# Seven half products for a and b of the first mixture, in a float32 kernel of attention and two mixtures

## The chip, the cores and the metric

The kernel runs on one core of a Trainium2 chip. The time is the device time of one execution in microseconds (us). The kernel before takes 1160.54 us, the median of three runs (1160.22 to 1160.78). The engines are PE (matrix products, weight loads listed as PEld), DVE (vector), ACT (activation), POOL, and SP, which here only issues DMAs.

## The reference

All data is float32; 4 batches, 8 heads, 576 rows, head width 64. With x of 2304 tokens by 512:

```python
q_s = softmax(q, over the head's 64)          # exp(q - max), divided by its sum + 1e-9
k_s = softmax(k, over the 576 rows)
x   = q_s @ (k_s^T @ v)                       # -> (2304, 512)
a, b = x @ w1, x @ w2                         # each 512 -> 1024
x   = (a * b @ w3) @ w_out                    # -> (2304, 512)   "first mixture"
p   = probs / (sum(probs) + 1e-9)
out = sum over 4 experts e: p[:, e] * (relu(x @ w1[e]) @ w2[e])   # 512 -> 1024 -> 512
```

## The kernel before

Every float32 operand of a large product is split into a rounded part "hi" and a remainder "lo", and the product is three matmuls: hi by hi, hi by lo, lo by hi (`three`, L1013 to L1017). ACT or POOL copies the hi part, DVE or POOL subtracts to make the lo part.

The 2304 tokens are six blocks of 384 (`TB`), or three pairs of blocks. The kernel has three stretches. In the **attention** stretch the work on k, q and v is interleaved, by an order written out by hand on each engine, with W = w3 @ w_out (`w_part`, L1020; eight row blocks `m`), so that the first mixture is a * b @ W. `kv(b)` sums over the rows of batch b, `kv_scale(b)` (L713, DVE) divides by the sum that `key_sum(b)` (L706) made, `query_transpose(i)` brings block i's queries under PE, and `attend(i, j)` (L1077) writes x of block i.

In the **first mixture** the loop runs over the blocks i and inside it over the eight column blocks m of 128 (`mlp_ab`, L1092): 24 matmuls of 384 columns give a and b of one (i, m). ACT copies a (L483), DVE multiplies (L738), ACT and DVE split the result into `g` (L487, L742), and when all eight are there, `mlp_y` (L1104) makes 96 matmuls for y of that block, summed in four PSUM banks over all m. That makes 6 x (8 x 24 + 96) = 1728 matmuls of 384 columns.

The **experts** already use seven half products: per group of 256 hidden columns (16 groups) and per pair of blocks (a "unit", 48 of them) the 2 x 2 block product (256 hidden by 512, 512 by 768 tokens) takes seven products of half size in place of eight (Strassen's way in Winograd's form). A `product` (L1218) is 6 matmuls of 384 columns. The weight forms `uf` (three quarters of the weight and four sums S1 to S4) are made by POOL (L366 to L382); the token forms are three quarters of y and four differences T1 to T4, made once per pair by DVE and ACT (`t_first`, `t_second`, `t_third`, `t_lo`, L855 to L888). Then 36 matmuls of 512 columns (`project`, L1226) take the hidden values to the output, and DVE adds them onto `acc` (L976). T1 of the last pair is made from y of the last block, so it waits for the end of the first mixture.

All stretches are ordered by semaphores between the engines; every engine goes through its own list in order.

## Time and profile before

| | |
|---|---|
| time, median of 3 | 1160.54 us |
| profiled execution: time, and its span in the trace | 1160.11 us, 1158.1 us |
| PE busy, matmuls | 1139.9 us (98%), 6304 |
| DVE busy | 586.5 us (51%) |
| ACT busy | 289.9 us (25%) |
| POOL busy | 285.3 us (25%) |
| granted PE clock over the span | 0.997 |

The span is from the first to the last instruction; some 2.0 us of the execution's time lie around it. A matmul's duration in the trace overlaps with the next one's, so what one costs on PE is read from start to start. Idle time of an engine that is not the bottleneck costs nothing.

### The profile page before, as it was taken

What the parts mean: (1) busy time and instruction counts of PE and PEld (TensorE: products, weight loads), DVE (VectorE), ACT (ScalarE), POOL (GpSimd) and SP (SyncE); (2) the same over time, 40 slices, a digit from 0 to 9 for tenths busy, and PEclk for the clock granted to TensorE, in tenths of its full rate; (3) what the DMA queues carried; (4) which work ended last, traced back from release to release, by engine and by line L of the source; (5) the groups of instructions that cost most, each with busy time, mean ns of one, the idle gap of its engine ahead of it and who ended that gap; (6) DMA issues with size and microseconds to landing.
All of it is one profiled execution on the core that took longest, in us unless ns stands there. A gap on an engine that the chain in (4) does not pass through costs nothing.

```text
span 1158.1 us, 16259 instructions
## 1 busy us (share of the span) xinstructions
PE 1139.9 (98%) x6304; PEld 1047.9 (90%) x6304; DVE 586.5 (51%) x878; ACT 289.9 (25%) x588; POOL 285.3 (25%) x350
## 2 busy tenths in 40 slices
PE   9999999999999899999999999999999999999998
PEld 7778999999999888989999989999998999999997
DVE  6974321212212965555555555555555555555555
ACT  5664221212212332112222111222221112222111
POOL 1574000000004024132242231322422314224210
PEclk9999999999999999999999999999999999999999
DMA  9741100000001000010010000100100001001012
...
DMA packets 12590, 46.58 MB, mean 40 GB/s; under 512 B 1552, under 2 KB 1552, under 8 KB 11536
## 3 DMA queue, kind: packets, MB, share of 16 engines
q1 hardware_dynamic: 12560, 46.18, 11.2%
...
q14 instruction: 11, 0.09, 0.0%
...
## 4 chain that ended last, share of the span: by engine, by line
PE 93%; DVE 4%; ACT 1%; issue 1%; DVEq 0%; ACTq 0%
PE b_ring L1016 9%; PE b_ring L1017 9%; PE b_ring L1015 9%; PE b_w L1015 7%; PE b_w L1017 7%; PE b_w L1016 7%; PE b_kv L1017 5%; PE b_kv L1016 5%; PE b_kv L1015 5%; PE b_w3t L1015 5%; PE b_w3t L1017 5%; PE b_w3t L1016 5%; PE b_kmax L1015 4%; PE b_kmax L1017 4%; PE b_kmax L1016 4%
## 5 line engine op out<-in xcount | busy, mean ns | idle before, releaser
L976 DVE SCALAR_TENSOR_TENSOR acc<-b_ring,pg,acc 128x512 f32<-128x512 f32 x180 | 135.1, 751 | 109.5 <-PE b_ring L1017 109.5
L1016 PE MATMUL b_ring<-u,hT 128*128 128x512 f32 x384 | 149.7, 390 | 0.0
L1017 PE MATMUL b_ring<-u,hT 128*128 128x512 f32 x384 | 149.6, 390 | 0.0
L1015 PE MATMUL b_ring<-u,hT 128*128 128x512 f32 x384 | 149.4, 389 | 0.0
L595 ACT ACTIVATE hT<-b_w 128x384 fp32r<-128x384 f32 x72 | 35.4, 492 | 449.6 <-DVE b_w L954 445.4
L380 POOL TENSOR_SCALAR uf<-stage 128x256 fp32r<-128x256 f32 x48 | 19.6, 408 | 332.3 <-PE b_w L1017 216.7
L976 DVE SCALAR_TENSOR_TENSOR acc<-b_kv,pg,acc 128x512 f32<-128x512 f32 x90 | 67.6, 751 | 60.0 <-PE b_kv L1017 59.9
L1016 PEld LDWEIGHTS b_ring<-u,hT 128*128 128x128 f32 x384 | 72.1, 188 | 15.6
L1015 PEld LDWEIGHTS b_ring<-u,hT 128*128 128x128 f32 x384 | 72.1, 188 | 15.4
L1017 PEld LDWEIGHTS b_ring<-u,hT 128*128 128x128 f32 x384 | 72.1, 188 | 15.1
L1017 PE MATMUL b_kv<-u,hT 128*128 128x512 f32 x192 | 75.5, 393 | 0.0
L1016 PE MATMUL b_kv<-u,hT 128*128 128x512 f32 x192 | 75.3, 392 | 0.0
L1015 PE MATMUL b_kv<-u,hT 128*128 128x512 f32 x192 | 74.8, 390 | 0.2 <-issue 0.2
L369 POOL TENSOR_TENSOR sums<-stage 128x256 f32<-128x256 f32 x16 | 11.8, 739 | 252.8 <-PE b_kmax L1017 252.8
L1015 PE MATMUL b_w<-xy_hi,w 128*128 (+1 forms) x192 | 64.4, 336 | 0.0
L1017 PE MATMUL b_w<-xy_hi,w 128*128 (+1 forms) x192 | 64.2, 334 | 0.0
L1015 PE MATMUL b_kmax<-xy_hi,uf 128*128 128x384 f32 x192 | 64.2, 334 | 0.0
L1016 PE MATMUL b_w<-xy_lo,w 128*128 (+1 forms) x192 | 64.2, 334 | 0.0
L1017 PE MATMUL b_kmax<-xy_hi,uf 128*128 128x384 f32 x192 | 64.1, 334 | 0.0
L1016 PE MATMUL b_kmax<-xy_lo,uf 128*128 128x384 f32 x192 | 64.1, 334 | 0.0
L1015 PE MATMUL b_w3t<-tx,uf 128*128 128x384 f32 x144 | 49.1, 341 | 6.2 <-ACT snap L598 6.0
L936 DVE SCALAR_TENSOR_TENSOR hT<-b_w,hT 128x384 fp32r<-128x384 f32 x72 | 40.2, 558 | 29.4 <-ACT hT L595 27.0
...
## 6 DMA issues: line engine op xcount, KB each, us to landing
stage<-in_exp_w SPq DMA_DIRECT2D x32, 512.0 KB, 3.2
...
stage<-in_moe_w3t SPq DMA_DIRECT2D x8, 512.0 KB, 5.7
...
stage<-in_moe_w SPq DMA_DIRECT2D x8, 512.0 KB, 3.6
wraw<-in_moe_w_out SPq DMA_DIRECT2D x4, 512.0 KB, 6.4
```

The costliest lines, as they stand in the source:

```text
L369: nc.gpsimd.tensor_tensor(sums[:, 0], rA21, rA22, ALU.add).then_inc(pool_sum, 1)
L380: nc.gpsimd.tensor_scalar(uf[:, form, HI], of, 1.0, 0.0, ALU.mult, ALU.add).then_inc(pool_hi, 1)
L595: nc.scalar.activation(hT[:, HI, j, th, :], ps[:, 0:TB], ACT.Relu).then_inc(hi_done[blk], 1)
L936: nc.vector.scalar_tensor_tensor(hT[:, LO, j, th, :], ps[:, 0:TB], 0.0, hT[:, HI, j, th, :].bitcast(F32), ALU.max, ALU.subtract).then_inc( ...
L976: nc.vector.scalar_tensor_tensor(acc[:, tile, :], O_BANK[t % TT], scale, acc[:, tile, :], ALU.mult, ALU.add).then_inc(acc_added, 1)
L1015: nc.tensor.matmul(ps, w_hi_, x_hi_, start=start, stop=False, skip_group_check=onto)
L1016: nc.tensor.matmul(ps, w_hi_, x_lo_, start=False, stop=False, skip_group_check=onto)
L1017: return nc.tensor.matmul(ps, w_lo_, x_hi_, start=False, stop=stop, skip_group_check=onto)
```

## The change

The first mixture now goes the experts' way. The weight is a column block m of w1 and w2 above one another (a and b) by two halves of the 512; the other operand is two halves of the 512 by the two blocks of a pair. A **unit** n is a pair (m, pair), 24 of them: seven half products (42 matmuls) and, in `mix_out`, 8 tiles of 3 matmuls that take g of this m through W. The quarters of the result are a and b of the two blocks: DVE forms a (`a_first`, `a_second`), multiplies (`gate`) and splits (`gate_lo`). The columns m are outside and the pairs inside, so y can't be summed in PSUM over m any more: DVE adds each tile onto `whole` in SBUF (`mix_add`), which held x and holds y after the last m. The last two columns are taken pair by pair, (6,0), (7,0), (6,1), (7,1), (6,2), (7,2), with the forms of both in SBUF (`uf`, `uf_last`), so that y of pair 0 is complete four units before the end.

Weights: in place of ACT, DVE and POOL splitting w1 and w2 once per column block for all blocks (L332, L334, L478, L730), POOL makes seven forms per column (`weight_sums`, `weight_form`), and the splits of W's rows are POOL's too (`mix_rows`).

Tokens: x is copied to SBUF by ACT alone. For the three pairs of x, and again for the three pairs of y, seven forms are made: DVE the differences (`t_form`, 768 elements a partition), ACT all hi parts (`form_hi`), DVE the lo parts of T1 to T4 and POOL those of B11, B21, B22 (`form_lo`). The forms of pair 0 lie where w_out lay, so they wait for the last product of W.

On PE a slot goes: A11 of unit n, A22 and S4 of unit n-1, S2 and A12 of unit n, `mix_out` of unit n-1, S1 and S3 of unit n. The first product for the experts takes the place of the next unit's at the end, and the attention's last parts stand between the products of unit 0. The experts' own slots are as before. The queries', keys', values' and W's work is the same, in another order.

The core of the diff (indentation reduced):

```diff
+UNITS = [(m, pb) for m in range(KF - 2) for pb in range(NPB)]
+UNITS += [(m, pb) for pb in range(NPB) for m in (KF - 2, KF - 1)]
...
+xf = [at(f"xf{i}", [P, 7, 2, 2, TB], F32R, FORMS + i * 43008) for i in range(NPB)]
...
+whole = [at(f"whole{i}", [P, 2, KD, TB], F32, ACC + i * 12288) for i in range(NPB)]
...
+PLACE = {B11: (0, 0), B21: (0, 1), B22: (1, 1)}
...
+        engine.wait_ge(x_ready, NB * PAIRS)
...
+        of = sums[:, SUM_OF[form]] if form in SUM_OF else WHOLE_OF[form]
+        to = uf_of(m)
+        if m == KF - 1:
+            pool.wait_ge(w_split, KF - 2)
+        elif m:
+            pool.wait_ge(prod[form], users_of(m - 2 if m == KF else m - 1))
+        nc.gpsimd.tensor_scalar(to[:, form, HI], of, 1.0, 0.0, ALU.mult, ALU.add).then_inc(pool_hi, 1)
+        pool.wait_ge(pool_hi, m * 7 + MADE.index(form) + 1)
+        nc.gpsimd.tensor_tensor(to[:, form, LO], of, to[:, form, HI].bitcast(F32), ALU.subtract).then_inc(form_ready[form], 1)
+    def mix_rows(m):
...
+        if m == KF - 1:
+            pool.wait_ge(w_split, KF - 1)
+        elif m:
+            pool.wait_ge(mix_ready, MIX_TILES * users_of(m - 1))
+        nc.gpsimd.tensor_scalar(hi, w_raw[:, m, :], 1.0, 0.0, ALU.mult, ALU.add).then_inc(w_hi, 1)
+        pool.wait_ge(w_hi, m + 1)
+        nc.gpsimd.tensor_tensor(lo, w_raw[:, m, :], hi.bitcast(F32), ALU.subtract).then_inc(w_split, 1)
...
+    query_norm(4)
+    weight_form(0, S3)
+    weight_form(0, A22)
+    weight_form(0, S4)
+    query_norm(5)
+    form_lo(0, B11)
+    form_lo(0, B21)
+    form_lo(0, B22)
+    form_lo(1, B11)
+    form_lo(1, B21)
+    form_lo(1, B22)
...
+    weight_sums(KF - 2)
+    for form in MADE:
+        weight_form(KF - 2, form)
+    weight_sums(KF - 1)
+    weight_form(KF - 1, A11)
+    weight_form(KF - 1, S2)
+    mix_rows(KF - 2)
+    for form in (A12, S1, S3, A22, S4):
+        weight_form(KF - 1, form)
+    mix_rows(KF - 1)
+    weight_sums(KF)
+    form_lo(3, B11)
+    form_lo(3, B21)
+    form_lo(3, B22)
+    form_lo(4, B11)
...
+    def form_hi(u, form):
...
+        if form >= T1:
+            act.wait_ge(t_raw[form - T1], u + 1)
+        elif u < NPB:
+            room_for_x_forms(act, pb)
+            act.wait_ge(x_copied, 2 * PAIRS * (pb + 1))
+        else:
+            act.wait_ge(prod[USER[form]], LAST[pb] + 1)
+            act.wait_ge(mix_added, MIX_TILES * (LAST[pb] + 1))
+        nc.scalar.activation(xf[pb][:, form, HI], of_form(pb, form), ACT.Copy).then_inc(f_hi[form], 1)
...
+    w_rows(7)
+    form_hi(0, B11)
+    form_hi(0, B21)
+    form_hi(0, B22)
+    q_transposed(4, 0, 4)
+    form_hi(0, T1)
+    x_part(4, 0, 2)
+    snap_p1(0)
+    form_hi(0, T2)
+    x_part(4, 2, 4)
+    q_transposed(5, 0, 4)
+    form_hi(0, T3)
+    snap_p6(0)
+    x_part(5, 0, 2)
+    form_hi(0, T4)
+    x_part(5, 2, 4)
+    form_hi(1, B11)
+    form_hi(1, B21)
+    snap_p7(0)
...
+    mix_begin(NM - 3)
+    form_hi(3, B11)
+    mix_end(NM - 3)
+    form_hi(3, T1)
...
-    def x_part(i, c0, c1):
-        for c in range(c0, c1):
-            dve.wait_ge(x_hi, PAIRS * i + c + 1)
-            nc.vector.tensor_tensor(xy[LO][:, i, c, :], x_bank(i, c)[:, 0:TB], xy[HI][:, i, c, :].bitcast(F32),
-                                    ALU.subtract).then_inc(x_split, 1)
...
-    def gate(i, m):
-        b_bank = bank[2 * (m % 2) + 1][:, 0:TB]
-        dve.wait_ge(a_copied, i * KF + (m + 1))
-        nc.vector.tensor_tensor(b_bank, b_bank, a_sb[:, m % 2, :], ALU.mult).then_inc(gated, 1)
...
+    def t_form(u, form):
...
+            nc.vector.tensor_tensor(to, quarter(pb, 1, 0), quarter(pb, 0, 0), ALU.subtract).then_inc(t_raw[0], 1)
+        elif form == T2:
+            dve.wait_ge(t_raw[0], u + 1)
+            nc.vector.tensor_tensor(to, quarter(pb, 1, 1), xf_raw[pb][:, T1, LO], ALU.subtract).then_inc(t_raw[1], 1)
+        elif form == T3:
+            nc.vector.tensor_tensor(to, quarter(pb, 1, 1), quarter(pb, 1, 0), ALU.subtract).then_inc(t_raw[2], 1)
...
+            nc.vector.tensor_tensor(to, quarter(pb, 0, 1), xf_raw[pb][:, T2, LO], ALU.subtract).then_inc(t_raw[3], 1)
+    def form_lo(u, form):
+        pb = u % NPB
...
+        dve.wait_ge(f_hi[form], u + 1)
+        nc.vector.tensor_tensor(xf[pb][:, form, LO], of_form(pb, form), xf[pb][:, form, HI].bitcast(F32),
+                                ALU.subtract).then_inc(f_ready[form], 1)
...
+    def a_first(n):
+        dve.wait_ge(snapped[0], n + 1)
+        dve.wait_ge(prod[A12], n + 1)
...
+        nc.vector.tensor_tensor(a_sb[:, 0, :], Y_BANK[:, 0:TB], snap[:, 0, :], ALU.add).then_inc(c11_ready, 1)
...
+    def mix_add(n, t0, t1):
...
+        for t in range(t0, t1):
+            half, d = t // KD, t % KD
+            dve.wait_ge(mix_ready, MIX_TILES * n + t + 1)
+            to, ps = whole[pb][:, half, d, :], O_BANK[t % TT][:, 0:TB]
+            if m:
+                nc.vector.tensor_tensor(to, ps, to, ALU.add).then_inc(mix_added, 1)
+            else:
+                nc.vector.tensor_copy(to, ps).then_inc(mix_added, 1)
+    def mix_slot(n, ahead=True):
+        c22_part(n)
+        gate(n - 1, 0)
+        a_second(n - 1)
+        gate(n - 1, 1)
+        gate_lo(n - 1, 0)
+        gate_lo(n - 1, 1)
+        if ahead:
+            a_first(n)
+        mix_add(n - 1, 0, MIX_TILES)
...
+    query_sum(5)
+    t_form(0, T1)
+    t_form(0, T2)
+    t_form(0, T3)
+    key_sum(3)
+    kv_scale(3)
+    t_form(0, T4)
+    t_form(1, T1)
+    t_form(1, T2)
+    form_lo(0, T1)
+    t_form(1, T3)
+    form_lo(0, T2)
+    t_form(1, T4)
+    form_lo(0, T3)
+    a_first(0)
+    t_form(2, T1)
+    form_lo(0, T4)
+    t_form(2, T2)
+    t_form(2, T3)
+    c22_part(1)
+    t_form(2, T4)
...
+    gate(0, 1)
+    form_lo(1, T3)
+    gate_lo(0, 1)
+    mix_add(0, 0, 8)
...
+    t_form(3, T1)
+    t_form(3, T2)
+    mix_slot(NM - 3)
+    t_form(3, T3)
+    t_form(3, T4)
+    form_lo(3, T2)
+    mix_slot(NM - 2)
...
-    def mlp_ab(i, m):
...
-        for ab in range(2):
-            for c in range(KD):
-                last = three(bank[2 * (m % 2) + ab][:, 0:TB], w12[m][:, HI, ab, c, :], w12[m][:, LO, ab, c, :],
-                             xy[HI][:, i, c, :], xy[LO][:, i, c, :], c == 0, c == KD - 1)
-        last.then_inc(ab_ready, 1)
-    def mlp_y(i):
-        for c in range(KF):
-            pe.wait_ge(g_split, i * KF + (c + 1))
-            for d in range(KD):
-                last = three(bank[4 + d][:, 0:TB], wf[HI][:, c, d * P:(d + 1) * P], wf[LO][:, c, d * P:(d + 1) * P],
-                             g[:, c, HI, :], g[:, c, LO, :], c == 0, c == KF - 1)
-                if c == KF - 1:
-                    last.then_inc(y_ready, 1)
...
+    def product(weights, form, of, pb, ps, start):
+        for k in range(2):
+            last = three(ps[:, 0:TB], weights[:, form, HI, k, :], weights[:, form, LO, k, :], xf[pb][:, of, HI, k, :],
+                         xf[pb][:, of, LO, k, :], start and k == 0, k == 1, not start)
+        last.then_inc(prod[form], 1)
...
+    def mix_out(n, t0, t1):
...
+        for t in range(t0, t1):
+            half, d = t // KD, t % KD
...
+            if t % KD == 0:
+                pe.wait_ge(g_lo, 2 * n + half + 1)
+            if MIX_TILES * n + t >= TT:
+                pe.wait_ge(mix_added, MIX_TILES * n + t + 1 - TT)
+            elif t == 0:
+                pe.wait_ge(x_copied, NB * PAIRS)
+            three(O_BANK[t % TT][:, 0:TB], hi[:, d * P:(d + 1) * P], lo[:, d * P:(d + 1) * P],
+                  g[:, HI, half, :], g[:, LO, half, :], True, True).then_inc(mix_ready, 1)
+    def mix_slot(n):
+        mix_a11(n)
+        mix_a22(n - 1)
+        mix_s4(n - 1)
+        mix_s2(n)
+        mix_a12(n)
+        mix_out(n - 1, 0, MIX_TILES)
+        mix_s1(n)
+        mix_s3(n)
...
-    mlp_ab(0, 0)
-    attend(4, 0)
-    for n in (B * CHUNKS - 2, B * CHUNKS - 1):
-        pe.wait_ge(*kx_evicted(n))
-    mlp_ab(0, 1)
-    attend(4, 1)
-    query_transpose(5, 0, 1)
...
+    w_part(7, 2, 4)
+    kv(3, 0, 4)
+    query_transpose(4, 0, 4)
+    attend(4, 0)
+    mix_a11(0)
+    attend(4, 1)
+    query_transpose(5, 0, 4)
+    mix_s2(0)
+    attend(5, 0)
+    mix_a12(0)
+    attend(5, 1)
+    mix_s1(0)
+    mix_s3(0)
+    mix_a11(1)
+    mix_a22(0)
...
+    for n in range(3, NM):
+        mix_slot(n)
...
+    mix_out(NM - 1, 0, MIX_TILES)
```

## Rows read from the trace of the kernel before

**Rows 1.** Stretches: us; busy us (instructions) of each engine; clock, DMA share, GB/s.

```profile
0.00:100.00 100.00, 92.09 (x813) 74.50 (x813) 78.02 (x90) 60.34 (x108) 47.38 (x26) 1.00 0.63 228
...
260.00:300.00 40.00, 40.00 (x232) 40.00 (x231) 7.93 (x15) 7.33 (x16) 0.00 (x0) 1.00 0.00 0
```

**Rows 2.** Timeline of PE, first mixture: start, us, instruction (columns stay so below).

```profile
250.08 0.33 PE L1015 MATMUL b_w3t<-xy_hi,w 128*128 x1
...
254.24 0.33 PE L1015 MATMUL b_w<-xy_hi,w 128*128 x1
```

**Rows 3.** Timeline of PE where the first mixture ends; brackets: idle before, releaser.

```profile
400.71 0.34 PE L1017 MATMUL b_w3t<-xy_hi,uf 128*128 128x384 f32 x1
406.28 0.66 PE L1015 MATMUL b_w3t<-tx,uf 128*128 128x384 f32 x1 [5.24 <-ACT snap L598]
...
409.62 0.42 PE L1016 MATMUL b_w<-xy_lo,uf 128*128 128x384 f32 x1
...
414.07 0.45 PE L1015 MATMUL b_w3t<-tx,uf 128*128 128x384 f32 x1 [0.74 <-ACT snap L598]
```

**Rows 4.** Groups: operation, count, busy us, mean ns, idle before.

```profile
L1060 PE MATMUL b_kv<-vb,kx 128*64 128x64 f32 x320 | 10.6, 224 | 3.2 <-issue 3.2
...
L954 DVE TENSOR_TENSOR b_w<-b_w,snap 128x384 f32<-128x384 f32 x48 | 27.2, 567 | 18.0 <-PE b_w L1017 18.0
...
L858 DVE TENSOR_TENSOR tx_raw<-xy_hi,xy_lo 128x768 f32<-128x768 f32 x8 | 7.4, 950 | 0.0
...
L598 ACT ACTIVATE snap<-b_w 128x384 f32<-128x384 f32 x72 | 35.3, 491 | 34.6 <-PE b_w L1017 34.6
...
L586 ACT ACTIVATE tx<-tx_raw 128x768 fp32r<-128x768 f32 x9 | 7.3, 838 | 3.9 <-DVE tx_raw L880 2.0 <-DVE tx_raw L873 1.9
...
L382 POOL TENSOR_TENSOR uf<-sums,uf 128x256 fp32r<-128x256 f32 x64 | 47.4, 740 | 5.3
L390 POOL TENSOR_TENSOR u<-stage,u 128x1024 fp32r<-128x1024 f32 x16 | 38.3, 2395 | 1.3
...
L380 POOL TENSOR_SCALAR uf<-stage 128x256 fp32r<-128x256 f32 x48 | 19.6, 408 | 332.3 <-PE b_w L1017 216.7 <-PE b_w3t L1017 115.6
...
L387 POOL TENSOR_SCALAR u<-stage 128x1024 fp32r<-128x1024 f32 x16 | 16.9, 1058 | 117.7 <-PE b_ring L1017 117.7
...
L403 POOL TENSOR_TENSOR tx_raw<-xy_hi,xy_lo 128x768 f32<-128x768 f32 x1 | 1.9, 1915 | 26.5 <-PE b_ring L1017 26.5
```

**Rows 5.** Timeline of DVE: two that follow one another without a wait.

```profile
116.91 0.55 DVE L725 TENSOR_TENSOR xy_lo<-b_kv,xy_hi 128x384 fp32r<-128x384 f32 x1
117.38 0.55 DVE L742 TENSOR_TENSOR g<-b_kmax,g 128x384 fp32r<-128x384 f32 x1
```

**Rows 6.** Timeline of ACT: two such, merged.

```profile
93.30 0.87 ACT L461 ACTIVATE qT<-b_ring 128x384 f32<-128x384 f32 x2
```

**Rows 7.** Timeline: a product's last matmul, and DVE's operation on it.

```profile
613.39 0.34 PE L1017 MATMUL b_w<-xy_hi,uf 128*128 128x384 f32 x1
...
613.84 0.57 DVE L954 TENSOR_TENSOR b_w<-b_w,snap 128x384 f32<-128x384 f32 x1 [0.27 <-PE b_w L1017]
```

**Rows 8.** Timeline of DVE and POOL, operands in SBUF.

```profile
29.24 2.76 POOL L326 TENSOR_TENSOR qb<-qb,qrec 128x1536 f32<-128x1536 f32 x1 [4.74 <-DVE qrec L704]
30.69 2.39 DVE L658 TENSOR_TENSOR w3t_lo<-stage,w3t_hi 128x1024 fp32r<-128x1024 f32 x1
31.96 3.75 POOL L319 TENSOR_TENSOR qb<-qb,qmax 128x1536 f32<-128x1536 f32 x1
...
33.00 2.73 DVE L709 TENSOR_SCALAR rden<-dens 128x4 f32<-128x4 f32 x1
```

**Rows 9.** Timeline of DVE and POOL, DVE's first operand in PSUM.

```profile
99.58 2.38 POOL L334 TENSOR_TENSOR w<-stage,w 128x1024 fp32r<-128x1024 f32 x1
...
99.79 0.57 DVE L738 TENSOR_TENSOR b_w<-b_w,a_sb 128x384 f32<-128x384 f32 x1 [4.42 <-ACT a_sb L483]
```

**Rows 10.** DMA issues: count, KB each, us to landing.

```profile
stage<-in_exp_w SPq DMA_DIRECT2D x32, 512.0 KB, 3.2
```

More of the change, by code:

```diff
@@ L404, in _ @@
-            pool.wait_ge(t4_last, 1)
-            pool.wait_ge(t_raw, 4 * last + 2)
-            nc.gpsimd.tensor_tensor(raw_form(last, T4), spare(last, T4), raw_form(last, T2), ALU.subtract).then_inc(t4_last, 1)
+            form_lo(0, B11)
[4 more added lines that the diff above has]
+            form_lo(1, B22)
+            form_lo(2, B11)
+            form_lo(2, B21)
+            form_lo(2, B22)
+            for m in range(1, KF - 2):
+                weight_sums(m)
+                for form in MADE:
+                    weight_form(m, form)
+                mix_rows(m)
@@ L407, in _ @@
+            weight_form(KF, A11)
+            weight_form(KF, S2)
+            form_lo(4, B21)
+            weight_form(KF, A12)
+            form_lo(4, B22)
+            weight_form(KF, S1)
+            weight_form(KF, S3)
+            weight_form(KF, A22)
+            weight_form(KF, S4)
+            pool.wait_ge(mix_ready, MIX_TILES * NM)
+            u2_rows(0)
+            form_lo(5, B11)
+            form_lo(5, B21)
+            form_lo(5, B22)
             for gi in range(1, NG):
-                weight_sums(gi)
@@ new lines, in _ @@
+            gate_hi(1, 1)
+            for n in range(3, NM - 3):
+                mix_begin(n)
+                mix_end(n)
+            mix_begin(NM - 3)
+            form_hi(3, B11)
+            mix_end(NM - 3)
+            form_hi(3, T1)
+            form_hi(3, T2)
+            form_hi(3, B21)
+            mix_begin(NM - 2)
+            form_hi(3, B22)
+            mix_end(NM - 2)
+            form_hi(3, T3)
+            form_hi(3, T4)
+            mix_begin(NM - 1)
+            form_hi(4, B11)
@@ L979, in begin_c @@
-            def begin_c(n):
-                c11_part(n + 1)
-                relu_lo(B11, 0, 0, Y_BANK, n + 1)
-            begin_c(0)
-            finish_c(1, 1)
-            for form in (T1, T2, T3):
-                t_lo(NPB - 1, form)
-            add_out(1, 0, 0, True)
+            mix_add(0, 0, 8)
+            a_first(1)
+            form_lo(1, T4)
+            form_lo(2, T1)
+            c22_part(2)
+            form_lo(2, T2)
+            gate(1, 0)
+            a_second(1)
+            gate(1, 1)
@@ new lines, in _ @@
+            gate_lo(1, 0)
+            form_lo(2, T3)
+            mix_add(1, 0, 2)
+            gate_lo(1, 1)
+            mix_add(1, 2, 8)
+            a_first(2)
+            form_lo(2, T4)
+            for n in range(3, NM - 3):
+                mix_slot(n)
+                if n == 4:
+                    shares()
+            t_form(3, T1)
[5 more added lines that the diff above has]
+            mix_slot(NM - 2)
@@ new lines, in mix_operands, with mix_a11 @@
+            def mix_operands(n, form, of):
+                m, pb = UNITS[n]
+                if n == FIRST[m]:
+                    pe.wait_ge(form_ready[form], m + 1)
+                if m == 0:
+                    pe.wait_ge(f_ready[of], pb + 1)
+            def mix_a11(n):
+                m, pb = UNITS[n]
+                mix_operands(n, A11, B11)
+                if n == 0:
+                    pe.wait_ge(w_copied, KF)
+                product(uf_of(m), A11, B11, pb, X_BANK[n % 2], True)
@@ new lines, in _ @@
+            for n in range(3, NM):
+                mix_slot(n)
+            operands(0, 0, A11, B11)
+            product(uf, A11, B11, 0, X_BANK[0], True)
+            mix_a22(NM - 1)
+            mix_s4(NM - 1)
+            operands(0, 0, S2, T2)
+            pe.wait_ge(snapped[0], NM + 1)
+            product(uf, S2, T2, 0, X_BANK[0], False)
+            operands(0, 0, A12, B21)
+            pe.wait_ge(c11_ready, NM)
+            product(uf, A12, B21, 0, Y_BANK, True)
+            mix_out(NM - 1, 0, MIX_TILES)
```

1153 lines of the change are left out of this document (545 added, 608 removed).

## The prediction

> **What bounds the kernel now.** I read the stretches first. PE is busy in all of 260 to 300 us and in 92.1 of the first 100, at the full clock, while DVE has 8 of those 40 us and POOL none [rows 1]. So the kernel is as long as PE's list, plus the places where PE stands still. In the first mixture 24 matmuls of 384 columns start in 4.16 us: 0.1733 us each [rows 2]. The one large stop is where the mixture ends: PE's last matmul there starts at 400.71, the next at 406.28 after 5.24 us idle, since T1 of the last pair is made only then. From 406.28 to 409.62 the 10 starts take 3.34 us, not 1.73, 0.32 us each for most, which is the lower of the clock's two levels (1.2 GHz, not 2.4) after the stop; and 0.74 us go at 414.07, where ACT is still making forms [rows 3]. The groups [rows 4] then give each operation's duration.
>
> **What goes.** a and b take 6 x 8 x 24 = 1152 matmuls now and 24 units x 42 = 1008 then; W's part is 576 both times. 144 x 0.1733 = 25.0 us less on PE, which nothing hides [rows 2]. The stop where the mixture ends goes too, if y of pair 0 is complete four units early and its forms are made beside the last units: 5.24 + (3.34 - 1.73) + 0.74 = 7.6 us [rows 3]. Together -32.6.
> The Trainium skill (TensorE: Matmul & The Clock Gate, Back-to-back issue gap) has columns divided by 2.4 plus about 2.5 ns, so 162.5 ns for 384 columns. The rows show 173, so the trace differs; by the page the saving would be 144 x 0.1625 = 23.4 us, and I go by the trace.
>
> **A slot in the steady state.** 66 matmuls are 11.44 us; a product is 1.04, a tile of mix_out 0.52. Count from the start of A11(n). DVE's list is 15 operations of 384 elements, 0.57 us each [rows 4]; when nothing is waited for, the next starts 0.47 after the last [rows 5], so 7 to 8.5 us of 11.44: it fits, but the order matters. ACT's next copy of 0.49 starts 0.38 after the last (0.87 for two) [rows 6]. A result is there 0.45 us after its last matmul's start, 613.39 to 613.84, that is 0.28 behind the product's place on PE [rows 7]; I take that for ACT too. S2(n) ends at 4.16; ACT's snapshot 4.44 to 4.93; hi of the second half of g 4.82 to 5.31 (its gate was done at 4.6, behind A22(n-1), S4(n-1) and a_second); DVE's gate_lo at 5.34, a_first at 5.81, first mix_add 6.28 to 6.85. PE began mix_out at 5.20 (the first half of g was ready near 5.1) and wants the first of three banks back for its fourth tile at 6.76: it waits till about 6.9. From there DVE's 0.47 per tile is under PE's 0.52. So 0.14 a slot for some 20 slots: **+3**. The lower bound is 0. The upper: if an addition that waits for PE goes on at 0.59 (its 0.57 and a hand-over) and not 0.47, the eighth tile waits for the fifth addition, until 6.28 + 5 x 0.59 = 9.2, where PE wanted 8.84, and each restart costs some 0.1: 0.5 to 0.8 a slot, up to +16 to 19.
>
> **The start of the mixture.** This is the dear part. DVE's differences and its lo parts read two operands in SBUF, 768 elements, 0.95 us each [rows 4]; next start 0.87 (by the 0.09 of overlap in [rows 5]). POOL's lo part of that size is 1.9 (L403) [rows 4]. And the two exclude each other: DVE's operation of 1024 elements at 30.69 took 2.39 us in place of about 1.25 (0.95 x 1024 / 768), until 1.1 after POOL's ended at 32.00; POOL's next one, of 2.8 like the one before it, began at 31.96 and took 3.75; and DVE's 4-element one at 33.00 took 2.73 and ended with POOL's at 35.7 [rows 8]. With its first operand in PSUM DVE isn't touched (0.57 beside POOL) [rows 9], so the steady slots are safe. The Trainium skill says the same (SBUF, Who interferes with whom: a DVE instruction with two SBUF inputs blocks, and is blocked by, one of GpSimd that reads SBUF). By it the steady slots go free and the start doesn't, as costed here; the trace agrees.
> Zero is the end of W's last product, which pair 0's forms wait for. Behind it PE has kv(3) (10.6 / 4 = 2.7 us, [rows 4]) and four transposes, then attend(4,0), which needs kv_scale(3). That stands in DVE's list behind T1, T2, T3 of pair 0 and key_sum(3). POOL has query_norm(5) (2.8, [rows 8]) and the lo parts of B11, B21, B22. Each turn passes from one to the other: 2.8 + 3 x 0.9 + 3 x 1.9 = 11.2, kv_scale ends near 11.7, and PE has waited about 7 since 4 to 4.5. If query_norm(5) was done before, and key_sum comes ahead of a lo part, it is 3.
> From there to slot 3 PE needs 21 products less 2, two mix_outs (8.3) and the rest of the attention (4.5): 32.6. DVE needs 9 differences and 12 lo parts (18.3) and 31 others (15): 33.3, and six lo parts of POOL (11.4) may block it. I take 40: +8. Bounds: +1, all of POOL's under DVE's PSUM operations, to +12. Together **+15** (3 to 20). After a wait of 7 us the clock will be low as it was at 406 [rows 3]: **+2** (0 to 4). The attention before it loses DVE's x and W subtractions and gets a few of POOL's forms; PE's idle there was 7.9 [rows 1], and I cost the reordering at 0, plus or minus 3.
>
> **Where the mixture ends.** In a slot DVE's last addition ends near 10.3, and S4 needs c22_part by 2.1 of the next slot, so 2.8 us of extra work are free there. The code puts 2, 3, 4 and 3 operations of 0.87 before slots 21 to 24: 1.8, 2.6, 3.5, 2.8. One is over by 0.7. At the fourth POOL is making the experts' first forms (0.41 + 0.74 each, [rows 4]) and can hold DVE for 2 more. In slot 25, DVE has ten more operations than a usual expert slot, beside three lo parts of POOL: 1 to 2. u2 for the experts is loaded only after mix_out(23): 3.2 us [rows 10] + 1.06 + 2.4 [rows 4] = 6.7 against 6.3 of PE's work before `project`: 0.4. POOL's forms for column 7 (sums 3, form 1.2, load 3.2) come out just in time for A11 and A12. Sum **+5** (2 to 10).
>
> **Sum.** 1160.1 - 32.6 + 15 + 2 + 3 + 5 = 1152.5. The profiled time is 0.4 under the median, which changes nothing.
>
> **The rivals.** (A) As above, 1146 to 1159: chance 0.50. (B) The start doesn't collide: the queries are through before zero, and POOL's lo parts fall under DVE's work on PSUM. Start 4, clock 0: 1138. For it: DVE is relieved of some 16 us before that point, and 7 of its 8 us per slot are on PSUM. Against it: POOL's list puts all nine lo parts right behind query_norm(5). 0.22. (C) The other side: DVE's additions set the pace of every slot. With 0.8 in place of 0.14 a slot, 24 slots: 1152.5 - 3 + 19 = 1168. For it: 8 additions a slot that the kernel before left to PSUM, and only three banks. Against it: the 0.47. It decides from (7.6 + 3) / 24 = 0.45 us a slot on. 0.17. (D) The start and the end both come at their upper bounds, 20 + 4 and 10: 1164, and with a little less of either it is even: 0.11.
> Less than 0.2% (2.3 us) can't be told from no change here. Faster: A but its upper edge, and B, 0.66; within 0.2%: 0.10; slower: C and half of D, 0.24. The range goes from B to C: 1138 to 1168.
>
> **What would show it.** Matmuls 6160, not 6304. The steady slots, start of A11 to start of A11: 11.4 to 11.7 (C: over 11.9), with any wait at the fourth tile of mix_out on DVE. Between W's last product and slot 3, PE's idle, and whether it is released by kv_scale and by f_ready; DVE's and POOL's operations on SBUF stretched beyond 0.95 and 1.9. No stop over 2 us at the first expert slots, and the clock at full. The forecast is wrong if kv_scale(3) isn't what attend(4,0) waits for, if PE's idle in the attention changes by more than 3, or if the additions run at 0.57 and more.

## The result: 3 us faster, where 8 were forecast

The changed kernel takes 1157.07 us (median of 18, from 1153.85 to 1160.18), the kernel before 1160.3 on the same chip: ratio 0.9972, 95% interval 0.9964 to 0.9980. The forecast was 1152.5. The profiled execution took 1159.52 us, its span is 1157.3.

The page of the changed kernel: busy time, and of the 40 slices of 28.9 us those of PE and of the granted clock.

```profile
PE 1128.2 (97%) x6160; PEld 1028.6 (89%) x6160; DVE 712.4 (62%) x1102; ACT 306.6 (26%) x617; POOL 410.4 (35%) x516
...
PE   9996999999999879999999999999999999999998
...
PEclk9998899999999989999999999999999999999999
```

PE does 6160 matmuls, as forecast. PE's holes are at slices 4 to 5 and 14 to 15, the two ends of the first mixture. The same by stretches (us, then busy us and instructions of each engine, clock, DMA): up to W's last product, from there to slot 3, the steady slots, the mixture's end, the experts.

```profile
0.00:84.80 84.80, 81.74 (x683) 65.79 (x684) 58.94 (x63) 57.20 (x103) 43.69 (x35) 1.00 0.67 249
84.80:143.10 58.30, 45.44 (x314) 39.23 (x315) 51.64 (x58) 28.23 (x50) 34.12 (x24) 0.85 0.03 10
143.10:342.00 198.90, 198.90 (x1133) 194.63 (x1132) 133.06 (x261) 40.66 (x87) 83.88 (x132) 1.00 0.06 19
342.00:445.00 103.00, 93.91 (x482) 88.07 (x481) 81.71 (x126) 33.73 (x61) 41.88 (x40) 0.95 0.05 16
445.00:1157.30 712.30, 708.23 (x3557) 640.84 (x3555) 387.00 (x596) 146.78 (x319) 206.88 (x289) 1.00 0.08 27
```

They answer to [rows 1]. PE stands still for 3.1 us up to W's last product (in the kernel before for 7.9 in the first 100), for 12.9 us at the start of the mixture, and for 9.1 where the mixture ends. In the steady slots no stop is long enough to be listed.

**The steady slots.** DVE's timeline: `c22_part` (L839) of two slots that follow one another, and `mix_add` (L885).

```profile
155.57 0.57 DVE L839 TENSOR_TENSOR bank<-bank,snap 128x384 f32<-128x384 f32 x1 [2.05 <-ACT snap L518]
...
161.05 4.08 DVE L885 TENSOR_TENSOR whole<-bank,whole 128x384 f32<-128x384 f32 x8
...
167.17 0.57 DVE L839 TENSOR_TENSOR bank<-bank,snap 128x384 f32<-128x384 f32 x1 [1.06 <-ACT snap L518]
...
172.65 1.48 DVE L885 TENSOR_TENSOR whole<-bank,whole 128x384 f32<-128x384 f32 x3
```

A slot is 11.60 us; 11.58 was forecast. The eight additions start 0.46 to 0.52 apart, near the pace of [rows 5] and not at 0.57. Groups of the first 500 us, with the mean in ns behind the busy time:

```profile
L885 DVE TENSOR_TENSOR whole<-bank,whole 128x384 f32<-128x384 f32 x168 | 85.8, 554 | 0.2 <-PE bank L1105 0.2
...
L362 POOL TENSOR_TENSOR xf<-whole,xf 128x768 fp32r<-128x768 f32 x18 | 37.3, 2086 | 51.8 <-ACT xf L515 51.8
...
L818 DVE TENSOR_TENSOR xf<-xf_raw,xf 128x768 fp32r<-128x768 f32 x24 | 27.3, 1148 | 0.0
...
L808 DVE TENSOR_TENSOR xf_raw<-whole,xf_raw 128x768 f32<-128x768 f32 x6 | 9.8, 1631 | 0.1
```

The means above hold collisions as well as undisturbed operations. An addition with one operand in PSUM is 554 ns, like L954 in [rows 4]. The operations with both operands in SBUF are where the kernel pays: `t_form` of T4 (L808) has a mean of 1631 ns against 950 undisturbed, `form_lo` on DVE (L818) 1148, on POOL (L362) 2086, where the one at 356.47, with no DVE operation on SBUF beside it, takes 1.85 us.

**The start of the mixture.** DVE's timeline behind W's last product, then POOL's. DVE makes T1, T2, T3 of pair 0, then `key_sum(3)` (L776) and `kv_scale(3)` (L786).

```profile
84.80 1.46 DVE L800 TENSOR_TENSOR xf_raw<-whole 128x768 f32<-128x768 f32 x1 [0.17 <-PE bank L1105]
86.39 0.96 DVE L803 TENSOR_TENSOR xf_raw<-whole,xf_raw 128x768 f32<-128x768 f32 x1
87.27 1.49 DVE L805 TENSOR_TENSOR xf_raw<-whole 128x768 f32<-128x768 f32 x1
88.67 2.72 DVE L776 TENSOR_SCALAR rden<-dens 128x4 f32<-128x4 f32 x1
...
91.64 0.42 DVE L786 TENSOR_TENSOR kvs<-bank,rden 128x256 f32<-128x256 f32 x1
```

```profile
87.90 3.47 POOL L313 TENSOR_TENSOR qb<-qb,qrec 128x1536 f32<-128x1536 f32 x1
91.33 4.31 POOL L362 TENSOR_TENSOR xf<-whole,xf 128x768 fp32r<-128x768 f32 x2
```

It is the pattern of [rows 8]: the operation of 4 elements at 88.67 takes 2.72 us, beside POOL's `query_norm(5)` of 3.47 in place of 2.77. `kv_scale` ends 7.3 us behind W's last product, where the prediction had 11.7: DVE had one long operation of POOL to wait out, not `query_norm(5)` and three lo parts. Later `form_lo(0, T4)` and the differences T2 and T3 of pair 2 take 2.5 to 2.6 us each, beside POOL's three lo parts of pair 1 (from 109.06), and `c22_part(1)` stands behind them:

```profile
109.23 2.58 DVE L818 TENSOR_TENSOR xf<-xf_raw,xf 128x768 fp32r<-128x768 f32 x1
111.73 2.59 DVE L803 TENSOR_TENSOR xf_raw<-whole,xf_raw 128x768 f32<-128x768 f32 x1
114.25 2.55 DVE L805 TENSOR_TENSOR xf_raw<-whole 128x768 f32<-128x768 f32 x1
116.72 0.55 DVE L839 TENSOR_TENSOR bank<-bank,snap 128x384 f32<-128x384 f32 x1
```

PE's waits between W's last product and slot 3 (who waits, for whom, us, times, longest; two more are 0.7 and 0.4). What the profile puts down to "issue" ends at 101.66, when DVE has made the lo part of T2 (100.61, 0.95 us) that S2 needs.

```profile
PE bank L1103 <- DVE bank L839: 4.0, 1, 4.0
PE bank L1173 <- DVE kvs L786: 3.3, 1, 3.3
PE bank L1103 <- issue: 3.0, 1, 3.0
PE bank L1103 <- POOL xf L362: 1.4, 1, 1.4
```

Besides these stops, 26 matmuls of 384 columns start 0.32 us apart and not 0.173, at the lower of the clock's levels: 3.8 us more.

**Where the mixture ends.** `c22_part` of slots 21 to 27 starts at 352.90, 365.07, 377.45, 391.37, 405.00, 427.13 and 445.25. Against 11.60 for a slot of the mixture, and 15.51 for one of the experts, the steps between them are 0.57, 0.78, 2.31, 2.03, 6.6 and 2.6 us too long: 14.9 in all. PE's waits there (the waits put down to `c22_part` are 0.44 at 378 and 1.99 at 392):

```profile
PE bank L1103 <- ACT snap L518: 5.2, 2, 4.7
PE bank L1103 <- DVE bank L839: 2.4, 2, 2.0
PE bank L1103 <- POOL u L371: 1.4, 1, 1.4
```

Two stretches at the lower clock lie behind the stops: ten starts 0.32 us apart from 392.53 (1.5 us lost) and 17 from 427.70 (2.5 us lost). So 2.03 is this first stretch and a stop of 0.52; 6.6 is the stop of 1.44 for the experts' `u` and that of 4.71; and 2.6 is the second stretch.

The timeline of the largest, 4.71 us:

```profile
422.20 0.34 PE L1105 MATMUL bank<-xf,uf 128*128 128x384 f32 x1
422.78 1.48 DVE L805 TENSOR_TENSOR xf_raw<-whole 128x768 f32<-128x768 f32 x1
...
424.18 0.55 DVE L916 TENSOR_TENSOR bank<-bank,snap 128x384 f32<-128x384 f32 x1
...
425.16 1.56 ACT L515 ACTIVATE xf<-xf_raw 128x768 fp32r<-128x768 f32 x2
...
426.62 0.86 ACT L518 ACTIVATE snap<-bank 128x384 f32<-128x384 f32 x2
...
427.25 0.66 PE L1103 MATMUL bank<-xf,uf 128*128 128x384 f32 x1 [4.71 <-ACT snap L518]
...
427.70 0.53 PE L1104 MATMUL bank<-xf,uf 128*128 128x384 f32 x1
```

PE's last product ends near 422.5. DVE makes the third difference of pair 2 (L805) only at 422.78, and `begin_c(1)` (L916) behind it, which needs nothing from it. ACT waits for that, makes two hi forms (L515), and only then takes the snapshot (L518) that A22 waits for. The waits of 5.24 and 0.74 us in [rows 3] are gone, and one of 4.71 stands 21 us later. From 427.70 on the clock is at the lower of its levels, 0.32 us a start, as in [rows 3].

### The profile page after: what moved, and what is told of

Same layout as the page of the kernel before. It is cut to its first block, busy times and chain, and to the rows that moved or that the text cites. A ratio compares the mean times of both kernels' runs of the same rounds, so it can differ in the third digit from the quotient of the medians.

```text
span 1157.3 us, 16598 instructions
## 1 busy us (share of the span) xinstructions
PE 1128.2 (97%) x6160; PEld 1028.6 (89%) x6160; DVE 712.4 (62%) x1102; ACT 306.6 (26%) x617; POOL 410.4 (35%) x516
## 3 DMA queue, kind: packets, MB, share of 16 engines
q1 hardware_dynamic: 12560, 46.18, 11.3%
## 4 chain that ended last, share of the span: by engine, by line
PE 94%; DVE 3%; issue 1%; ACT 1%; DMA 0%; POOL 0%; DVEq 0%; POOLq 0%; ACTq 0%
PE bank L1103 31%; PE bank L1105 30%; PE bank L1104 30%; PE bank L1173 1%; PE bank L1132 1%; PE bank L1147 1%; PE bank L1331 1%; PE bank L1160 1%; DVE xf L818 1%; DMA u_raw<-in_exp_w 0%; DVE xf_raw L805 0%; DVE xf_raw L803 0%; DVE xf_raw L800 0%; DVE acc L942 0%; DVE rden L776 0%
## 5 line engine op out<-in xcount | busy, mean ns | idle before, releaser
L1103 PE MATMUL bank<-xf,uf 128*128 128x384 f32 x966 | 328.0, 340 | 15.4 <-ACT snap L518 5.9
L1105 PE MATMUL bank<-xf,uf 128*128 128x384 f32 x966 | 326.4, 338 | 0.0
L1104 PE MATMUL bank<-xf,uf 128*128 128x384 f32 x966 | 326.3, 338 | 0.0
L944 DVE SCALAR_TENSOR_TENSOR acc<-bank,pg,acc 128x512 f32<-128x512 f32 x270 | 202.7, 751 | 169.5 <-PE bank L1105 169.4
L555 ACT ACTIVATE hT<-bank 128x384 fp32r<-128x384 f32 x192 | 94.2, 491 | 516.3 <-DVE bank L916 446.3
L1103 PE MATMUL bank<-u,hT 128*128 128x512 f32 x576 | 224.5, 390 | 1.6 <-POOL u L371 1.4
L1105 PE MATMUL bank<-u,hT 128*128 128x512 f32 x576 | 225.0, 391 | 0.0
L1104 PE MATMUL bank<-u,hT 128*128 128x512 f32 x576 | 224.9, 390 | 0.0
L1103 PEld LDWEIGHTS bank<-xf,uf 128*128 128x128 f32 x966 | 183.8, 190 | 22.2 <-issue 15.8
L1104 PEld LDWEIGHTS bank<-xf,uf 128*128 128x128 f32 x966 | 184.0, 190 | 1.8
L1105 PEld LDWEIGHTS bank<-xf,uf 128*128 128x128 f32 x966 | 183.9, 190 | 0.0
L518 ACT ACTIVATE snap<-bank 128x384 f32<-128x384 f32 x216 | 105.9, 491 | 249.4 <-PE bank L1105 249.4
L904 DVE SCALAR_TENSOR_TENSOR hT<-bank,hT 128x384 fp32r<-128x384 f32 x192 | 107.1, 558 | 99.7 <-ACT hT L555 95.1
L1103 PEld LDWEIGHTS bank<-u,hT 128*128 128x128 f32 x576 | 108.3, 188 | 24.1 <-issue 2.2
L1105 PEld LDWEIGHTS bank<-u,hT 128*128 128x128 f32 x576 | 108.1, 188 | 22.6
L1104 PEld LDWEIGHTS bank<-u,hT 128*128 128x128 f32 x576 | 108.1, 188 | 21.5
L839 DVE TENSOR_TENSOR bank<-bank,snap 128x384 f32<-128x384 f32 x72 | 40.7, 566 | 74.6 <-ACT snap L518 74.6
L885 DVE TENSOR_TENSOR whole<-bank,whole 128x384 f32<-128x384 f32 x168 | 85.8, 554 | 0.2 <-PE bank L1105 0.2
L344 POOL TENSOR_TENSOR uf<-sums,uf 128x256 fp32r<-128x256 f32 x92 | 69.9, 760 | 7.7
```

The lines of the kernel that those rows point to most:

```text
L344: nc.gpsimd.tensor_tensor(to[:, form, LO], of, to[:, form, HI].bitcast(F32), ALU.subtract).then_inc(form_ready[form], 1)
L518: nc.scalar.activation(snap[:, i, :], ps[:, 0:TB], ACT.Copy).then_inc(snapped[i], 1)
L555: nc.scalar.activation(hT[:, HI, j, th, :], ps[:, 0:TB], ACT.Relu).then_inc(hi_done[blk], 1)
L839: nc.vector.tensor_tensor(W_BANK[:, 0:TB], Z_BANK[:, 0:TB], snap[:, 2, :], ALU.add).then_inc(c22_ready, 1)
L885: nc.vector.tensor_tensor(to, ps, to, ALU.add).then_inc(mix_added, 1)
L904: nc.vector.scalar_tensor_tensor(hT[:, LO, j, th, :], ps[:, 0:TB], 0.0, hT[:, HI, j, th, :].bitcast(F32), ALU.max, ALU.subtract).then_inc( ...
```

## Experiments

Each was timed beside the kernel before. The changed kernel's times spread over 6 us, so medians are compared.

**The changed kernel again.**

> The changed kernel itself, for a second trace on the chip of the others and for its own spread (1153.9 to 1160.2 in 18 runs, where the one before has 1.1). Theory: the steady slots (11.60 us) are the same in both traces and what differs is the low clock behind the stops, in the start and around 392 to 435. Rival: the steady slots differ.

1157.03 us, ratio 0.9969 [0.9956, 0.9981]. The steady slots are 11.60 in both traces. The two spans differ by 2.3 us, and 2.2 of them lie between W's last product and slot 3. The base for what follows is 1157.05.

**The 144 matmuls alone.** The kernel before with one of b's four chunks left out:

```diff
-for c in range(KD):
+for c in range(KD - ab):
```

> The kernel before, with the last of b's four products over the 512 left out in every block and column (144 matmuls of 384 columns fewer; b lacks a quarter of its sum). If PE sets the length of the first mixture, as the rows say, 144 x 0.1733 = 25.0 us go: 1135.3. If something else paces it (the gates on DVE and ACT, the weight loads), less goes: over 1140.

1136.49 us, ratio 0.9791 [0.9775, 0.9808]: 24.0 us less, where the sum had 25.0. The first term stands, to within 1 us.

**POOL's lo parts of x cut down.** In POOL's `form_lo`, with the products of the mixture reading the hi part in their place:

```diff
+if u < NPB:
+    nc.gpsimd.tensor_tensor(xf[pb][:, form, LO, 0, 0:8], of_form(pb, form)[:, 0, 0:8],
+                            xf[pb][:, form, HI, 0, 0:8].bitcast(F32), ALU.subtract).then_inc(f_ready[form], 1)
+    return
```

> The changed kernel; POOL's nine lo parts of x's forms (pairs 0 to 2) are cut from 768 elements to 8, and the first mixture's products take the hi part in their place (so a and b lack those remainders). Theory 1, POOL and DVE exclude each other on SBUF at the start: DVE's operations of 1.5 to 2.7 us between 84 and 130 us go back to 0.95, the waits of 3.3, 3.0, 1.4, 4.0 and 0.7 before slot 3 shrink to a third or less, 8 to 12 us less: 1145 to 1149. Theory 2, the lists are too long or in the wrong order and the collisions are only where DVE would wait anyway: 0 to 3 us less, over 1154.

1146.61 us (the median of three, 1142.32 to 1148.69; the fourth took 1380.95 at a mean granted clock of 0.753, and no trace of it is kept), ratio 0.9870 [0.9838, 0.9903]: 10.4 less than the changed kernel, known to some 3 us. PE's waits at the start in this run:

```profile
PE bank L1177 <- DVE kvs L790: 3.3, 1, 3.3
PE bank L1107 <- DVE xf L822: 1.7, 1, 1.7
PE bank L1107 <- DVE bank L843: 0.7, 1, 0.7
```

5.7 us in place of 12.8. The wait of 4.0 for `c22_part(1)` is 0.7, and the differences ahead of it, 2.59 and 2.55 us in the changed kernel, take 0.95 each. DVE's and POOL's turns in SBUF are the cause of most of the loss at the start. The run takes away POOL's own time as well, for which PE waited 1.4 us directly; the two are not separated. The Trainium skill states such a lock (SBUF — State Buffer, Who interferes with whom), between a DVE instruction with two inputs in SBUF and one of POOL that reads SBUF. This run agrees.

**POOL's lo parts of y cut down.** The same cut with `if u >= NPB`. The products are left as they were, and the experts read the old remainders of x.

> The changed kernel; POOL's nine lo parts of y's forms are cut from 768 elements to 8 (the experts use x's old remainders there). Theory 1: the stops of 2.0 us at 392 and 4.7 us at 427 and the low clock behind them go, since T4's, T3's and the lo parts on DVE take 0.95 and not up to 2.6: 6 to 10 us less, 1147 to 1151. Theory 2, DVE's ten added operations in slot 25 and ACT's snapshot behind form_hi(5, T4) make the stop in any case: 4.7 shrinks by less than 2 and the time is over 1154.

1152.44 us, ratio 0.9917 [0.9887, 0.9947]: 4.6 less, from four executions that lie between 1147.86 and 1155.29, so the size is uncertain by as much again. The stop at slot 24 went from 1.99 to 0.56, that of 4.71 to 2.79. A part of the end is the same lock, not all.

**`kv_scale(3)` first.** In DVE's list `key_sum(3)` stands ahead of `query_sum(5)`, `kv_scale(3)` behind `t_form(0, T1)`.

```diff
+key_sum(3)
 query_sum(5)
 t_form(0, T1)
+kv_scale(3)
 t_form(0, T2)
 t_form(0, T3)
-key_sum(3)
-kv_scale(3)
```

> The changed kernel with one edit in DVE's order: key_sum(3) and kv_scale(3) are taken ahead of most of pair 0's differences, so that attend(4,0) finds its keys scaled. Theory (DVE's and POOL's operations on SBUF form one chain at the start, whose length sets when slot 3 begins): the stop of 3.3 us at 92 goes to under 1, but the chain is as long as before, and the stops at 101.7 and 117.4 grow by about what was saved; the time is 0 to 2 us under the changed kernel, ratio 0.998 to 1.000. Rival (each stop is an order of its own): the 3.3 us and the half clock behind them are saved whole, 3.5 to 5 us, ratio 0.996.

1158.05 us, ratio 0.9978 [0.9969, 0.9987]: nothing gained. One line of PE's waits at the start (another, for `c22_part(1)`, is 4.0 as before):

```profile
PE bank L1103 <- issue: 6.1, 2, 4.0
```

The wait for `kv_scale` is gone, and the two put down to "issue" (at 92.3 and 101.8) are 6.1 us, where one was 3.0. The stop at 101.8 grew from 3.0 to 4.0, and one of 2.1 stands at 92.3. The work ahead is a chain, and a stop removed at its head comes back further down.

**The order where the mixture ends.** ACT's snapshot ahead of the late hi forms, and on DVE the late difference behind the products' work.

```diff
 relu_c11(1)
+slot_begin(2, 0)
 form_hi(5, T3)
 form_hi(5, T4)
-slot(2, 0)
+relu_c11(2)
...
 form_lo(5, T2)
-t_form(5, T3)
 begin_c(1)
 finish_c(2, 0)
+t_form(5, T3)
 form_lo(5, T1)
```

> The changed kernel with one edit where the first mixture ends: in ACT's list the snapshot for A22 of slot 25 stands ahead of the hi forms (5,T3), (5,T4) and of the second relu, and DVE takes t_form(5,T3) and form_lo(5,T1) behind the products of column 6. Theory (A22 of slot 25 waits for ACT's snapshot, which stands behind two forms whose differences DVE makes late): the stop of 4.7 us at 427 falls to about 1.7, and the half clock after it goes: 3 to 5 us less, ratio 0.996 to 0.997. Rival (DVE's ten added operations are themselves what PE waits for): the stop stays at 4 or more, at 427 or one slot later, ratio 0.999 to 1.001.

1150.95 us (1150.59 to 1151.86), ratio 0.9919 [0.9906, 0.9933]: 6.1 less, more than expected. PE's waits where the mixture ends:

```profile
PE bank L1104 <- ACT snap L518: 2.3, 2, 1.8
PE bank L1104 <- DVE bank L840: 2.2, 2, 1.7
```

The stop of 4.7 is 1.77. Behind it the granted clock stays at 1.00 (418 to 430 us), where the changed kernel has 0.69 (425 to 436). By the two traces the stop is 2.9 us shorter and the low clock costs 2.5 less. No operation was removed: the stop was one of order.

**Additions ahead of `a_first`.**

```diff
+mix_add(n - 1, 0, 2)
 if ahead:
     a_first(n)
-mix_add(n - 1, 0, MIX_TILES)
+mix_add(n - 1, 2, MIX_TILES)
```

> The changed kernel with one edit in the slots: DVE takes the first two of mix_out's eight additions ahead of a_first of the next slot. Theory (the fourth tile of mix_out waits for the first addition, which waits behind a_first; 0.16 us in each of 20 slots): slots from 11.60 to about 11.44, 3 us less, ratio 0.997. Rival (the 0.16 is what each wait on PE costs, whoever ends it): slots stay at 11.60, ratio 1.000. Third: a_first comes too late for A22's successor and slots grow to 11.7 or more, 2 us slower.

1159.72 us, ratio 0.9992 [0.9983, 1.0001]: 2.7 slower; a slot is 11.75. DVE's timeline in a slot of this run, `a_first` (L865) among the additions (L885):

```profile
172.70 1.02 DVE L885 TENSOR_TENSOR whole<-bank,whole 128x384 f32<-128x384 f32 x2 [0.16 <-PE bank L1106]
173.64 0.55 DVE L865 TENSOR_TENSOR a_sb<-bank,snap 128x384 f32<-128x384 f32 x1
174.10 3.02 DVE L885 TENSOR_TENSOR whole<-bank,whole 128x384 f32<-128x384 f32 x6
```

The same in the changed kernel:

```profile
172.19 0.55 DVE L865 TENSOR_TENSOR a_sb<-bank,snap 128x384 f32<-128x384 f32 x1
172.65 1.48 DVE L885 TENSOR_TENSOR whole<-bank,whole 128x384 f32<-128x384 f32 x3
```

In the changed kernel the first addition stands directly behind `a_first`, and starts 0.65 us after the first tile's last matmul (172.00). Here it starts 0.44 after it (172.26). The start to the fourth tile, 0.22 and then 0.28 us in the changed kernel, is 0.17 again. But the third addition now stands behind `a_first`, and PE waits for it at the sixth tile: 0.35 us from start to start (174.35 to 174.70), then 0.28. A slot is 0.31 over the 11.44 of its 66 matmuls, in place of 0.16. So the first theory had the wait right and its cure wrong, and the time is that of the third. With one addition in front, in place of two, it was not tried.

**The order at the start.** `kv_scale(3)` early, pair 0 finished first, the rest as the products want it; ACT's T2 ahead of T1 and of its snapshot. DVE's list:

```diff
+key_sum(3)
 query_sum(5)
 t_form(0, T1)
+kv_scale(3)
 t_form(0, T2)
-t_form(0, T3)
-key_sum(3)
-kv_scale(3)
 t_form(0, T4)
+t_form(0, T3)
+form_lo(0, T2)
+form_lo(0, T1)
+form_lo(0, T3)
 t_form(1, T1)
 t_form(1, T2)
-form_lo(0, T1)
-t_form(1, T3)
...
```

> The changed kernel with the whole start taken in another order: on DVE key_sum(3), query_sum(5), T1(0), kv_scale(3), T2, T4, T3 of pair 0, then its lo parts, and the differences of slots 1 and 2 in the order in which the products want them; ACT's hi forms of slot 0 in the order T2, T1 and ahead of its snapshot. No operation is added or left out. Theory (the start is a chain on DVE and POOL, and the order of that chain decides how much of it PE sees): the time from W's last product to slot 3 goes from 58.6 to about 53, 4 to 6 us less, ratio 0.995 to 0.9965. Rival (the chain's length alone counts): the stops move but their sum stays, ratio 0.999 to 1.001.

1152.28 us, ratio 0.9931 [0.9917, 0.9944]: 4.8 less. PE's waits at the start sum to 10.0 us in place of 12.8. Moving `kv_scale` alone gave nothing, reordering the whole start gave 4.8.

**Both orders.** The edits of the last and of the order at the end together.

> The changed kernel with both orders together, that of x5 where the mixture ends and that of x7 at the start. The two places are 250 us apart and share no buffer and no wait. Theory (stops at the two ends of the mixture are independent): the gains of x5 (6.1 us) and x7 (4.8) add up, 1146 us, ratio 0.9875 to 0.989. Rival (the stops of the one are carried by work that the other moved, or the chip's clock gives back only one of them): 1149 or more, ratio 0.990 and up.

1147.54 us, ratio 0.9898 [0.9882, 0.9915]: 9.5 less of the 10.9 that they give apart. They add up within the spread.

**DVE's extra work spread over the slots.**

```diff
 t_form(3, T3)
 t_form(3, T4)
-form_lo(3, T2)
-mix_slot(NM - 2)
+mix_slot(NM - 2, within=lambda: form_lo(3, T2))    # behind c22_part
 form_lo(3, T1)
 form_lo(3, T3)
-form_lo(3, T4)
 t_form(4, T1)
-mix_slot(NM - 1)
+mix_slot(NM - 1, within=lambda: form_lo(3, T4))
 t_form(4, T2)
-t_form(4, T4)
+mix_slot(NM, ahead=False, within=lambda: t_form(4, T4))
 t_form(4, T3)
-mix_slot(NM, ahead=False)
```

> The kernel of x8 with DVE's differences and lo parts for the experts spread over slots 21 to 25 in place of up to four in a row ahead of one c22_part: one of them between c22_part and the first gate of a slot, where DVE stands idle for about 1 us, and at most two ahead of a c22_part. Theory (S4 of slots 22 to 24 waits for c22_part, which stands behind three or four operations of SBUF): the stops at 378 and 392 go, 2 to 3 us less than x8, ratio 0.9855 to 0.987. Rival (POOL's weight forms stretch DVE's operations wherever they stand): the stop moves to a gate or to T1 of the next slot, and the time is that of x8 within 1 us.

1145.45 us, ratio 0.9876 [0.9860, 0.9893]: 2.1 less than both orders. It leaves nothing out and is 14.7 us faster than the kernel before, timed beside it (1160.17). PE's waits where the mixture ends:

```profile
PE bank L1103 <- ACT snap L518: 3.2, 2, 1.9
```

No wait for `c22_part` is left. One of 1.4 us came at 397 (ACT's snapshot), and 1.9 stay at the second expert slot.

**All of POOL's lo parts cut down.** The kernel of the last run, with the cut for every u; all products, the experts' too, read the hi part in their place.

> The kernel of x9 with all eighteen lo parts that POOL makes cut to 8 of 768 elements, the products reading the hi part in their place; the same number of matmuls, of waits and of operations. What is left is a changed kernel in which POOL hardly meets DVE in SBUF. Theory (the exclusion of DVE and POOL is the larger part of what is still lost at the two ends): 6 to 9 us less than x9, about 1136, ratio 0.978 to 0.981. Rival (the order has taken up what the exclusion cost, and the rest is DVE's own work): within 3 us of x9.

1134.17 us, ratio 0.978 [0.9764, 0.9797]: 11.3 less than with the work spread, more than expected.

**Those of y alone.** Again the kernel with the work spread, with the cut for `u >= NPB`.

> The kernel of x9 with POOL's nine lo parts of y cut to 8 of 768 elements and those of x left whole. It splits the 11.3 us between x9 and x10. Theory (with the end in its new order, what DVE and POOL still cost each other lies at the start): 1 to 3 us less than x9, about 1143.5, ratio 0.985 to 0.987, and the stop of 1.87 at the second expert slot goes. Rival (half of it is at the end): 5 us less, 1140, ratio 0.983.

1141.91 us, ratio 0.9838 [0.9822, 0.9855]: 3.5 less. So 3.5 of the 11.3 lie at the end and 7.8 at the start: more at the end than the theory had (1 to 3), less than the rival (5). PE's waits where the mixture ends:

```profile
PE bank L1107 <- ACT snap L522: 1.4, 1, 1.4
PE bank L1107 <- DVE bank L844: 0.5, 1, 0.5
```

The stop of 1.87 at the second expert slot is gone.

**DVE's old work given back.** The changed kernel with 24 spare reductions in DVE's list (0.67 us each by the trace):

```diff
+def spare(k):
+    for _ in range(k):
+        c = next(column)
+        nc.vector.tensor_reduce(out=spares[:, c:c + 1], in_=snap[:].rearrange("p a n -> p (a n)")[:, 0:512],
+                                op=ALU.max, axis=AX.X).then_inc(spared, 1)
```

> The changed kernel with 24 reductions of 512 elements added to DVE's list in the attention, about 0.6 us each, 14 us in all, spread about where the kernel before had DVE's 8 lo parts of W (0.68 us) and 16 of x (0.54 us). Theory (W's last product ends 6 us sooner than I had reckoned because DVE lost that work, and with it the waits of kv and attend): small stops come back before 90 us, W's last product ends 3 to 6 us later than at 84.8, and the time is 3 to 6 us over the changed kernel, ratio 1.000 to 1.002. Rival (the 6 us come from PE's new order in the attention, in which kv(2) and the attend calls stand later): W's last product stays within 1 us, ratio 0.997.

1160.65 us, ratio 1.0003 [0.9993, 1.0012]: 3.6 slower. W's last product in this run, then in the changed kernel:

```profile
89.98 0.40 PE L1134 MATMUL bank<-wout_hi,w3t_lo 128*128 128x512 f32 x1
```

```profile
84.37 0.39 PE L1105 MATMUL bank<-wout_hi,w3t_lo 128*128 128x512 f32 x1
```

It ends 5.6 us later. 0.4 of that is there from W's first product on, behind a memset that the spare reductions need. One stop of 2.7 us came at 83.96, at a transpose (L1161) that waits for DVE's `key_rows`, and behind it six matmuls of 512 columns start 0.42 to 0.57 us apart, not 0.23.

The theory holds in size: with that much on DVE's list PE is late again. The stops don't fall where the kernel before had them, since PE's order is the new one. The reverse, the kernel before with less on DVE's list, was not run.

## Why the prediction was wrong

**Right.** The 144 matmuls (25.0 forecast, 24.0 by their own run). The old stop, 7.6, which is gone. The steady slots, 11.60 against 11.58, with the wait at the fourth tile, behind `a_first`. Rival C, DVE's additions as the pace of every slot, is refuted, with additions 0.46 to 0.52 apart. The mechanism at the start: DVE and POOL take turns in SBUF, operations of 0.95 take 2.5. Rival B is refuted, rival A is what happened at the start. (By its own terms B's sum is 1139.5, not 1138, and the start's 40 less 32.6 is 7.4, not 8; neither changes a reading.)

**Where the mixture ends: the step that failed.** The prediction had +5 (2 to 10), the profiled run has 14.9. The term that was mis-sized is "in slot 25, DVE has ten more operations than a usual expert slot, beside three lo parts of POOL: 1 to 2". It measured a stop of 4.71, with 2.5 us of low clock behind it. I had added up DVE's work and set it against the time free in the slot. I had not followed ACT's list, in which the snapshot stood behind two hi forms, which stood behind DVE's latest difference. Moving these few entries gave 6.1 us back.

The other terms: ahead of slots 23 and 24 I had 0.7 + 2, and `c22_part` came 0.78 and 2.31 late there, and 0.57 at slot 22, for which I had nothing. The wait for `u` was put at 0.4 and was 1.44: `u` came to POOL 4.6 us after its DMA was issued (401.18 to 405.81), not 3.2. Nor had I priced a low clock behind new stops here, though I had for the start: 4.0 us in all. Spreading DVE's work gave 2.1, taking POOL's lo parts away a further 3.5. With the 6.1 that is 11.7 of the 14.9.

**The start.** Forecast 15 + 2 for the clock. From W's last product to slot 3 the trace has 58.3 us; PE's own work there was put at 32.6 + 4, so the loss is 21.7. That is 5 over the forecast and within the bounds of its two terms (3 to 20, and 0 to 4). PE's idle is 12.9 of it, less than the 15; the low clock is 3.8 on the matmuls of 384 columns alone, where the forecast had 2; the other 5 are not assigned. The first wait, for `kv_scale`, was shorter (until 7.3 us after W, not 11.7), and the loss came later, with POOL's lo parts of pairs 0 and 1 beside DVE's work on pairs 0 to 2. By the runs 4.8 of it is order and 7.8 is the lock, POOL's own time included.

**The attention.** Costed at 0, plus or minus 3. PE's idle there fell by about 5 (by 3.7 in the second trace), and W's last product moves by 5.6 when DVE gets its work back. I had noted that DVE is relieved of some 16 us before that point, and used it only as a point for rival B.

**The sum.** Misses of +9.9 at the end, +4.7 at the start and -5 to -6 in the attention make +8.6 to +9.6, and the 1.0 by which the matmuls' own run fell short makes up to +10.6; the profiled run is 7.0 over the forecast. The 1.6 to 3.6 us left are not settled. The small restarts of PE in the mixture of the kernel before, which no term took off, are 1.0 of them: ten starts of 0.26 to 0.28 us between 94 and 121, and none up to 400. That the time still lies between A's 1146 and 1159 is in part luck: a gain that was costed at 0 covers over a third of the two losses. Of the prediction's own signs of being wrong two came: PE's idle in the attention changed by more than 3, and a stop over 2 us, with a low clock, stands at the first expert slots.

**Of the whole.** The changes of order and the cuts by place, from one trace each: from the start of W's last matmul to `c22_part(3)`, and what the six steps of `c22_part` from slot 21 on have too much.

| kernel | median | start | end |
|---|---|---|---|
| changed, first and second trace | 1157.05 | 59.6, 57.4 | 14.9, 14.8 |
| order at the end | 1150.95 | 59.2 | 6.4 |
| order at the start | 1152.28 | 55.9 | 11.5 |
| both orders | 1147.54 | 54.4 | 7.6 |
| and DVE's work spread | 1145.45 | 54.9 | 5.2 |
| and POOL's lo parts of y cut | 1141.91 | 54.7 | 2.2 |
| and those of x cut | 1134.17 | 46.5 | 2.4 |

Each edit moves the place at which it was made. The end is 11.4 to 14.9 in the seven traces in which neither its order nor POOL's work there was touched, so what a single trace shows there is known to some 3 us. From 1157.05 to 1134.17 the runs take off 22.9 us: 9.5 by the two orders, 2.1 by spreading, 11.3 by the lock. Without any loss the sum has 1160.1 - 32.6 = 1127.5. The change saves 33 us of PE's time and at first gives 29 of them back, nearly all at the two ends of the mixture. Whether POOL's lo parts could be moved beside DVE's operations on PSUM, with all of the computation kept, was not tried.
